# Two row-group matmuls of an attention and MLP kernel divided by columns, with a semaphore between their parts

## The edit

In 46 of the 49 chunks (all but the first two and the last) the six matmuls become eight. The two opening ones of tiles 8 and 9 are divided by columns: the first 128 columns stay on row groups 2 and 3, the other 384 go to row groups 0 and 1, behind tiles 6 and 7. A bank is opened by the front part, so the back parts wait on a semaphore that the second front part raises. The weights of tiles 8 and 9 are also needed in rows 0 to 63; they are copied into M_x by one transfer for each batch.

```diff
+        M_x = sb("M_x", [64, B, 128], F16)
...
+        x_spread, fronts_done = sem("x_spread"), sem("fronts_done")
...
+            def spread_weights(b):
+
+                sp.wait_ge(r_low, b + 1)
+                sp.dma_start(M_x[:, b, :], M_r[64:128, b, 2 * 128:3 * 128]).then_inc(x_spread, 16)
...
             spread(1, 1)
+            spread_weights(0)
...
                         spread(n + 2, half, n)
+                    if kind == MIX_REST and half == 1:
+                        spread_weights(1)
...
+            def rest_split(n, half, b):
+                def part(weights, t, group, blocks, first, stop):
+                    src = PT if group == 0 else PR
+                    at = slice(32 * group, 32 * group + 32)
+                    return pe.matmul(by_tile(ps[:, 2 * slot(t // 2) + t % 2, 0:CHUNK])[:, blocks, :], weights,
+                                     tokens(src[at, :, :], half)[:, blocks, :], start=first, stop=stop,
+                                     skip_group_check=True)
+
+                def rows(group, block):
+                    return M_r[32 * group:32 * group + 32, b, 128 * block:128 * block + 128]
+
+                every, front, back = slice(0, 4), slice(0, 1), slice(1, 4)
+                part(rows(0, 2), 6, 0, every, False, True)
+                part(rows(1, 2), 7, 1, every, False, True).then_inc(h_ready, 1)
+                part(rows(2, 2), 8, 2, front, True, False)
+                part(rows(3, 2), 9, 3, front, True, False).then_inc(fronts_done, 1)
+                part(rows(2, 1), 10, 2, every, True, False)
+                part(rows(3, 1), 11, 3, every, True, False)
+                pe.wait_ge(fronts_done, n - 1)
+                part(M_x[0:32, b, :], 8, 0, back, False, False)
+                part(M_x[32:64, b, :], 9, 1, back, False, False)
...
-                    rest(2, range(4), half, b, (4,))
-                    rest(1, (2, 3), half, b, (5,))
+                    if isinstance(n, int) and n < 2 or is_last(n):
+                        rest(2, range(4), half, b, (4,))
+                        rest(1, (2, 3), half, b, (5,))
+                    else:
+                        if isinstance(n, int) and n in (2, WHOLE):
+
+                            pe.wait_ge(x_spread, 16 if n == 2 else 32)
+                        rest_split(n, half, b)
```

## The computation

```python
B, N, C, A, F = 2, 12480, 128, 49, 2048
scale = 1 / sqrt(C)
def sm(a, b):
    s = scale * (a @ b.transpose(0, 2, 1))
    e = np.exp(s - s.max(-1, keepdims=True))
    return e / (e.sum(-1, keepdims=True) + 1e-09)
agent_v = sm(agents, k) @ v            # 49 rows of 128 for each batch
attn = sm(q, agents) @ agent_v         # 12480 rows of 128 for each batch
h = attn.reshape(B * N, C) @ w_in      # 24960 x 2048
g = maximum(h, 0) + alpha * minimum(h, 0)
out = g @ w_out                        # 24960 x 128
```

## The kernel as it stood

| what | value |
| --- | --- |
| median of 3 runs | 882.77 us |
| the profiled execution, its own time | 881.79 us |
| its span in the profile | 880.0 us |
| TensorE matmul busy | 872.7 us, 99%, 5392 matmuls |
| VectorE busy | 658.1 us, 75% |
| ScalarE busy | 517.5 us, 59% |
| GpSimd busy | 70.8 us, 8% |
| chain that ended last, on TensorE | 96% |
| granted TensorE clock | 1.0 |

### Profiler output for the unedited kernel

The page is one execution under the profiler, slowest core; times in us unless marked ns, Lnnn a source line. Parts: engine busy times, 40 slices in busy tenths (PEclk is TensorE's granted clock), DMA queues, the critical chain, the costliest instruction groups (busy, mean ns, idle before and its releaser), DMA issues.

```text
span 880.0 us, 15168 instructions
## 1 busy us (share of the span) xinstructions
PE 872.7 (99%) x5392; PEld 440.6 (50%) x5392; DVE 658.1 (75%) x976; ACT 517.5 (59%) x721; POOL 70.8 (8%) x95
## 2 busy tenths in 40 slices
PE   9999999999999999999999999999999999999998
PEld 9854555555544545444444444444444444444445
DVE  4788788777878687787777777777777777777754
ACT  2556667666565556555666556565665665665553
POOL 4722111211000000000000000000000000000000
PEclk9999999999999999999999999999999999999999
DMA  9943222222222331121112112111111121111110
GB/s 353 364 156 104 63 65 88 81 63 84 85 88 88 110 127 38 39 53 46 38 39 64 37 42 61 39 40 58 40 51 46 40 63 36 42 60 35 30 36 22
DMA packets 60429, 66.26 MB, mean 75 GB/s; under 512 B 36416, under 2 KB 41952, under 8 KB 59360
## 3 DMA queue, kind: packets, MB, share of 16 engines
q1 hardware_dynamic: 59952, 65.51, 23.9%
q10 hardware_dynamic: 432, 0.16, 0.1%
HBM read 41.60 MB, written 12.78 MB: 62 GB/s over the span
## 4 chain that ended last, share of the span: by engine, by line
PE 96%; DVE 2%; DMA 1%; SPq 1%; ACT 0%; issue 0%; DVEq 0%; ACTq 0%
PE ps L726 58%; PE ps L696 20%; PE ps L717 8%; PE ps L516 2%; PE ps L661 1%; PE ps L591 1%; PE ps L583 1%; PE ps L742 1%; PE ps L871 1%; DVE r_lo L1413 1%; SPq L368 1%; PE ps L621 1%; DMA kv_s<-kT 0%; DVE k_top L1260 0%; PE ps L692 0%; PE ps L641 0%
## 5 line engine op out<-in xcount | busy, mean ns | idle before, releaser
L1413 DVE SCALAR_TENSOR_TENSOR r_lo<-ps,r_hi 128x1024 f16<-128x1024 f32 (+1 forms) x392 | 455.1, 1212 | 177.0 <-ACT r_hi L1135 177.0
L1135 ACT ACTIVATE r_hi<-ps 128x1024 f16<-128x1024 f32 (+1 forms) x392 | 373.3, 1019 | 177.8 <-PE ps L717 170.6
L726 PE MATMUL ps<-r_hi,w_hi 128*128 128x512 f16 (+1 forms) x784 | 241.3, 381 | 0.0
L726 PE MATMUL ps<-r_hi,w_lo 128*128 128x512 f16 (+1 forms) x784 | 237.8, 381 | 0.0
L726 PE MATMUL ps<-r_lo,w_hi 128*128 128x512 f16 (+1 forms) x784 | 237.1, 380 | 0.0
L696 PE MATMUL ps<-PT,M_a 128*128 128x512 f16 x768 | 214.3, 381 | 0.4 <-issue 0.4
L726 PEld LDWEIGHTS ps<-r_lo,w_hi 128*128 128x128 f16 x784 | 76.6, 98 | 84.3
L726 PEld LDWEIGHTS ps<-r_hi,w_hi 128*128 128x128 f16 x784 | 76.4, 98 | 81.6 <-issue 3.0
L696 PEld LDWEIGHTS ps<-PT,M_a 128*128 128x128 f16 x768 | 63.2, 98 | 107.9 <-issue 51.9
L726 PEld LDWEIGHTS ps<-r_hi,w_lo 128*128 128x128 f16 x784 | 71.4, 98 | 72.2
L1142 ACT ACTIVATE y<-ps,out_unscale 128x512 f32<-128x512 f32 x48 | 33.0, 687 | 95.6 <-PE ps L726 95.6
(11 more groups left out here) (169 smaller groups left out, 638.1 us busy)
## 6 DMA issues: line engine op xcount, KB each, us to landing
q_s<-qT SPq DMA_DIRECT2D x48, 256.0 KB, 2.7
out<-y SPq DMA_DIRECT2D x48, 256.0 KB, 2.0
kv_s<-kT SPq DMA_DIRECT2D x23, 512.0 KB, 4.1
kv_s<-vP SPq DMA_DIRECT2D x12, 514.5 KB, 8.1
kv_s<-vS SPq DMA_DIRECT2D x6, 1028.5 KB, 6.0
PR<-PT SPq DMA_DIRECT2D x147, 32.0 KB, 1.8
PT<-stack SPq DMA_TRANSPOSE x196, 2.3
w_lin<-w_out SPq DMA_DIRECT2D x1, 1024.0 KB, 11.3
```

Of the source, the lines that this page charges most:

```text
L726: mm = pe.matmul(ps[:, OUT, 0:wide], w[:, 2 * p + u, :], r[:, p, u, 0:wide], start=(p == 0 and u == 0 and k == 0), stop=(p == PAIRS - 1 an ...
L1135: act.activation(r_hi[:, p, :, 0:wide], ps[:, at:at + 2, 0:wide], ACT.Relu).then_inc(hi_ready, 1)
L1413: dve.scalar_tensor_tensor(out=r_lo[:, p, :, 0:wide], in0=ps[:, at:at + 2, 0:wide], scalar=0.0, in1=r_hi[:, p, :, 0:wide], op0=ALU.max, op ...
```

## Timing with the edit

Slower: a run takes 1.3% more time than it did.

The changed kernel takes 893.82 us (median of 4 runs, 892.52 to 896.12), the kernel before 882.81 us (median of 4): ratio 1.0128, 95% interval 1.0111 to 1.0144. It is slower by 11.0 us. The forecast was 885.5 us, with a range up to 893.0.

A forecast was written before the change was run, and what follows sets the result against it. TensorE, busy 872.7 of 880.0 us, was taken to bound the kernel. Against 2.5 us saved stood wait losses of 0 to 4 or 7 to 11 us; the middle case, weighted a little towards late signals, gave 885.5 us, range 880.3 to 893.

The forecast's parts named there:

- TensorE bounds the kernel: Whole kernel: TensorE, busy 872.7 of 880.0 us, sets the time; start distance of full-array matmuls around the six row-group ones counts.
- The columns moved save 0.054 us a chunk: Row-group matmuls, running freely: 128 fewer streamed columns take away 0.054 us in each of 46 chunks, 2.5 us, 0.28%.
- The fronts are done at their own 0.05 us of streaming and 0.16 us of latency: 128-column parts of tiles 8 and 9: done at 512.31 us at the earliest; the 384-column parts start at 512.37 to 512.46.
- side branch: Fronts' signal comes only behind the 512-column matmuls issued ahead (512.48 us): loss 0.16 to 0.25 us a chunk, 7 to 11 us.
- the branch in which each signal goes by its own matmul: Wait between fronts and 384-column parts, signal not held by matmuls ahead: loss 0 to 0.09 us a chunk, 0 to 4 us.
- The cost from signal to weight load and on: Behind the fronts' signal: wait 0.03 to 0.04 us, as on VectorE; then weight load 0.09 us, of which part may show.
- The new copies of weights are two small transfers and free: Copies of the weights of tiles 8 and 9 into M_x: two small transfers, claimed to cost nothing.
- The strongest way to the other side: Wait is over before the first two row groups are free, weight loads hide, whole saving shows: 880.3 us.

## Afterwards

### Why the prediction was wrong

The change divides two 512-column matmuls into fronts of 128 columns and late parts of 384, and the main cause of the loss is the wait between them. TensorE waits in each of 46 chunks for the signal of the second 128-column front, and that signal comes only behind the two 512-column matmuls issued ahead of it on other row groups: 0.450 us after the first row-group matmul, although the short one's own record ends at 0.23. That makes each chunk 0.221 us longer, 10.2 us in all; the kernel lost 11.0 us. With the short matmuls issued first and nothing else changed the signal came at 0.247 us and the kernel took 885.15 us instead of 893.82; with the two ahead cut to 128 columns it came at 0.290 us (886.91 us); without any wait, in a kernel that adds the 384-column parts onto tiles 6 and 7 and so leaves them out of tiles 8 and 9, it took 883.02 us. And with the tile ahead at 512 columns but raising no semaphore, the front's signal still came only at 0.424 us: it is the matmul ahead that holds it, and the signal ahead adds only the other 0.026 us.

Point by point:

- TensorE bounds the kernel, and only the distance between the full matmuls around the step counts: right. The chunk distance grew by 0.221 us, that of the step from 0.55 to 0.77.
- The columns moved save 0.054 us a chunk if nothing waits: right. Without the wait a chunk took 16.112 us instead of 16.172, 0.060 less.
- The fronts are done at their own 0.05 us of streaming and 0.16 us of latency, and the late parts start at 0.28 to 0.37 us after the first matmul: this is the step that failed. The signal came at 0.450 us and the late parts started at 0.496 us. (The terms as given add up to 0.25 to 0.35 us, not 0.28 to 0.37; the miss does not hang on that.) The prediction had the true case as a side branch, signals that come behind the matmuls issued ahead, with 0.16 to 0.25 us a chunk and 7 to 11 us in all. The measured 0.221 and 10.2 us lie in it, but the figure forecast was taken near the branch in which each signal goes by its own matmul. The range, too, stopped short of the side branch: 0.25 us in 46 chunks is 11.5 us, which is 894.3 us, and the range ended at 893. The Trainium skill says in "TensorE: Matmul & The Clock Gate", section "Part 3: Packing small matmuls — row/col tiling", that matmuls on different tiles of the array keep program order at their start and at their end. This case agrees: the short one signalled 0.043 us behind the matmul ahead of it, both where that one signalled at 0.407 us (512 columns) and where it did at 0.247 us (128 columns). By that rule and the 0.39 us that a 512-column record had in the profile before, the branch forecast could not happen.
- The cost from signal to weight load and on: right in size. The load came 0.042 us behind the signal (forecast 0.03 to 0.04, from a wait of VectorE for itself), and the matmul began with the load, so the 0.09 us of the load's record did not add.
- "The new copies of weights are two small transfers and free": wrong. The second one stood behind other transfers of SyncE's queue, was issued at 483.28 us and landed 1.8 us later; TensorE stood 1.75 us for it. With that copy issued earlier the idle time was gone. In the median this could not be seen (894.10 us with the copy early, 893.82 with it late). The profile with the copy early started its first chunk 2.2 us later, and an estimated 1.7 us of that is the clock: granted 0.81 from 60 to 69 us, against 1.00 in the other. With the clock set apart the early copy is worth an estimated 1.1 to 1.6 us. The 10.2 us of the chunks and these 1.75 together are 11.9 us, the measured loss is 11.0, with an interval of 9.8 to 12.7.
- The strongest way to the other side, that the wait is over in time and the whole saving shows: this did not happen. The saving is there only with both waits gone, that for the fronts and that for the late copy. A kernel with neither, which leaves the late parts out of tiles 8 and 9, took 881.05 us against 883.09 of the kernel before (ratio 0.998, 0.9968 to 0.9992).

Left open: why the kernels without the wait for the fronts are 0.2 to 0.3 us slower in four of the first ten chunks than in their neighbours.

### What to carry to other kernels

Before a signal is put on a short matmul, look at what stands ahead of it in TensorE's program: here it signalled no earlier than those, though they ran on other row groups. Issue the short one first (here that took 885.15 us instead of 893.82, still no gain over the kernel before), or put enough other work between it and the wait, which was not tried here. Where the columns gained are worth 0.05 us, a wait that adds a pass of 0.22 us costs more than they bring. And a small transfer takes its place in its queue: issue one that opens a new stage as soon as its source is ready, not behind a chunk's transfers. When a difference of 1 or 2 us in 890 is to be read from medians, compare executions with the same granted clock: in the kernel before, 0.998 instead of 1.0 went with 1.0 us, and 0.996 with 2.6 us.

### What was unexpected of the hardware

The profile's record of a matmul does not end where its signal is: the 128-column front has a record of 0.224 us, and its signal came 0.440 us after its start behind long matmuls and 0.244 us after it with nothing ahead. For a chain that runs over a semaphore, the start of the waiter tells more than the end of the record. A wait on a register's value that was already met cost nothing: 883.36 us with it, 883.02 us without, and the same 0.483 us from the first row-group matmul to the next full one.

An idle time can cost more than itself. In one execution, with the short matmuls first, TensorE stood 1.95 us for the late copy, then the granted clock fell to 0.50, and the chunk was 3.70 us longer than its neighbours. In four other profiles TensorE stood 1.16 to 1.75 us at the same place and the clock did not fall.
